# Key pieces issued from a second DMA queue at the start of a fused attention and mixture-of-experts kernel

## The edit

The keys of the six near units 4, 5, 8, 9, 13 and 14 are issued on ScalarE's DMA queue in place of SyncE's, two transfers a unit: units 4 and 5 before the first activation, unit 8 before the exponentials of step 0, unit 9 between their two halves, unit 13 between the halves of step 1, unit 14 after them. On SyncE's queue unit 13 now stands behind the far values of step 1; the buffers and what waits for them are as they were.

```diff
+            def load_half_q(n):
+                load_raw(sp, UNITS[n][0], q, 0, UNITS[n][1])
...
-            for n in range(PAIRS, 2 * PAIRS):
-                load_half(n)
-            load_half(8)
-            load_half(9)
+            load_half_q(4)
+            load_half_q(5)
+            load_half(6)
+            load_half(7)
+            load_half_q(8)
+            load_half_q(9)
             load_half(10)
             load_half(11)
             load_near(0)
             load_far(0)
             load_half(12)
-            load_half(13)
             load_far(1)
-            load_half(14)
+            load_half_q(13)
+            load_half_q(14)
             load_half(15)
...
+            def load_half_k(n):
+                load_raw(act, UNITS[n][0], k, 64, UNITS[n][1])
...
             for g, sub in UNITS[:PAIRS]:
                 load_raw(act, g, k, 64, sub)
+            for n in (4, 5):
+                load_half_k(n)
             act.wait_ge(zeroed, 1)
...
             for g, sub in UNITS[:PAIRS]:
                 copy_q(g, sub)
+            load_half_k(8)
             exps(0, 0)
+            load_half_k(9)
             exps(0, 1)
             for g, sub in UNITS[PAIRS:2 * PAIRS]:
                 copy_q(g, sub)
             exps(1, 0)
+            load_half_k(13)
             exps(1, 1)
+            load_half_k(14)
```

## What the kernel has to compute

```python
batch, n_heads, seq, head_dim = (4, 8, 576, 64)
def _attn_ref(q, k, v):
    window, dilation = 32, 4
    scores = np.matmul(q, k.transpose(0, 1, 3, 2)) / np.sqrt(D)
    mask_plain = (rel >= 0) & (rel < window)                                 # heads 0-3, "near"
    mask_dil = (rel >= 0) & (rel < window * dilation) & (rel % dilation == 0)  # heads 4-7, "far"
    ...
    return np.matmul(softmax(scores), v)
def _moe_ref(x, w_in, w_out):          # x 2304 x 512, w_in 512 x 2048, w_out 2048 x 512
    h = x @ w_in
    return (h * np.cos(h)) @ w_out
def _moe2_ref(x, w_gate, w_noise, noise, w1, w2):   # 8 experts 512 -> 1024 -> 512, top 2
    ...
```

## Where the time went without the edit

| what | value |
|---|---|
| measured time | 1033.39 us |
| profiled execution, its span | 1031.85 us, 1030.1 us |
| TensorE matmul busy, whole span | 987.8 us (96%) |
| VectorE, ScalarE, GpSimd busy | 565.4, 435.8, 350.9 us |
| 0 to 12 us: TensorE busy, ScalarE busy, granted clock | 4.75 us, 3.10 us, 1.00 |
| 12 to 20 us | 4.81 us, 3.74 us, 0.83 |
| 20 to 30 us | 5.74 us, 7.10 us, 0.67 |
| 30 to 40 us | 7.62 us, 3.69 us, 0.50 |
| 40 to 50 us | 9.49 us, 6.01 us, 0.60 |
| 60 to 80 us | 17.47 us, 11.61 us, 0.66; DMA share 1.04 |

### Profiler output for the unedited kernel

How to read it: one execution, slowest core, us unless ns; L and a number is a source line. 1 busy time by engine, 2 the same in 40 slices (tenths; PEclk the granted TensorE clock), 3 DMA queues, 4 the chain that set the end, 5 groups by cost and what they waited for, 6 DMA issues and landing times. The chain is left out here.

```text
span 1030.1 us, 18874 instructions
## 1 busy us (share of the span) xinstructions
PE 987.8 (96%) x6776; PEld 872.9 (85%) x6776; DVE 565.4 (55%) x1166; ACT 435.8 (42%) x1020; POOL 350.9 (34%) x376
## 2 busy tenths in 40 slices
PE   5788799999999999999999999999999999999998
PEld 4676689888988889889888878989898999999896
DVE  3467657657657666576576763434444444424422
ACT  4568546554453454454546633313232333313211
POOL 0347668422222212122222163324151514233241
PEclk8679699999999999999999999999999999999999
DMA  5797226300000000000404352435353442444040
GB/s 139 158 180 177 42 80 201 132 19 2 31 1 0 31 1 0 31 1 26 169 2 143 126 175 86 156 132 172 112 174 125 134 155 86 142 147 159 31 118 29
DMA packets 79400, 98.41 MB, mean 96 GB/s; under 512 B 39299, under 2 KB 51331, under 8 KB 79328
## 3 DMA queue, kind: packets, MB, share of 16 engines
q1 hardware_dynamic: 67344, 65.67, 21.4%
q0 software_dynamic: 10000, 31.15, 9.8%
q10 hardware_dynamic: 1984, 0.62, 0.2%
HBM read 79.35 MB, written 20.07 MB: 97 GB/s over the span
## 5 line engine op out<-in xcount | busy, mean ns | idle before, releaser
L2069 POOL TENSOR_TENSOR g_lo<-gate,g_hi 128x384 fp32r<-128x384 f32 x95 | 97.6, 1028 | 284.0 <-ACT g_hi L1330 284.0
L1390 ACT ACTIVATE uh_hi<-ps 128x306 fp32r<-128x306 f32 (+1 forms) x112 | 47.8, 426 | 274.9 <-PE ps L205 274.9
L203 PE MATMUL ps<-ux_hi,w_lo 128*128 128x306 f32 (+1 forms) x448 | 135.8, 303 | 0.9 <-DVE uh_lo L1777 0.9
L204 PE MATMUL ps<-ux_lo,w_hi 128*128 128x306 f32 (+1 forms) x448 | 136.5, 305 | 0.0
L205 PE MATMUL ps<-ux_hi,w_hi 128*128 128x306 f32 (+1 forms) x448 | 136.0, 304 | 0.0
L203 PE MATMUL ps<-x_hi,w_lo 128*128 128x384 f32 x384 | 134.8, 351 | 0.1
L204 PE MATMUL ps<-x_lo,w_hi 128*128 128x384 f32 x384 | 130.4, 340 | 0.0
L205 PE MATMUL ps<-x_hi,w_hi 128*128 128x384 f32 x384 | 130.3, 339 | 0.0
L1777 DVE SCALAR_TENSOR_TENSOR uh_lo<-ps,uh_hi 128x306 fp32r<-128x306 f32 (+1 forms) x112 | 53.2, 476 | 136.5 <-ACT uh_hi L1390 135.6
L203 PE MATMUL ps<-w_hi,g_lo 128*128 128x512 f32 x288 | 114.0, 396 | 0.5 <-DVE g_lo L1738 0.5
L205 PE MATMUL ps<-w_hi,g_hi 128*128 128x512 f32 x288 | 114.1, 396 | 0.0
(11 more groups left out here) (253 smaller groups left out, 2038.2 us busy)
## 6 DMA issues: line engine op xcount, KB each, us to landing
xT<-in_w SPq DMA_DIRECT2D x32, 1024.0 KB, 6.2
out<-table SPq DMA_DIRECT2D x18, 256.0 KB, 3.8
y_rows<-y_sb SPq DMA_DIRECT2D x6, 768.0 KB, 4.0
y_sb<-in_w_out SPq DMA_DIRECT2D x16, 256.0 KB, 3.1
near_val<-in_v SPq DMA_DIRECT2D x4, 576.0 KB, 7.1
w_raw<-in_w_in SPq DMA_DIRECT2D x4, 512.0 KB, 6.3
y_sb<-in_w_in SPq DMA_DIRECT2D x8, 256.0 KB, 3.0
far_val<-in_v SPq DMA_DIRECT2D x12, 128.0 KB, 5.0
```

Source lines behind the costliest of these rows:

```text
L203: nc.tensor.matmul(psum, s_lo, m_hi, start=start, stop=False)
L204: nc.tensor.matmul(psum, s_hi, m_lo, start=False, stop=False)
L1390: nc.scalar.activation(u_h[0][:, f, piece_at[piece]], psH[:, f % 2, 0:PIECE[piece]], ACT.Relu).then_inc(u_hhi, 1)
L2069: nc.gpsimd.tensor_tensor(g2[1][:, f % 2, :], gate[:, f % 2, :], g2[0][:, f % 2, :], ALU.subtract).then_inc(glo_done, 1)
```

## Expected

A chain of turns, copies, scores, maxima and exponentials, with SyncE's issuing and ScalarE in it, sets the early pace. Scores 2.7 us late against 1.6 saved, less up to 0.5, gave about +0.6 us: 1034.0 us, range 1030.5 to 1037.5.

## Measured

The kernel now needs 0.64% less time.

The changed kernel takes 1026.67 us (median of three, 1026.04 to 1026.73) against 1033.39 us: a ratio of 0.9936, 95% interval 0.9914 to 0.9959. Timed again beside the experiments it took 1024.12 us (six runs, 1022.55 to 1026.88) against 1032.60 us (17 runs): 0.9924, interval 0.9897 to 0.9952. It is faster, by 0.6 to 0.8%; the forecast was 1034.0 us, hardly any change.

What follows compares the result with a forecast made beforehand.

Steps and rivals of the forecast that it cites:

- no change: Whole kernel: total within 0.3% of before, chance 0.58; the point forecast was about +0.6 us.
- The step that failed: On ScalarE: the 7.7 us of issues taken off SyncE are put on ScalarE, unit 8's being free in 3.53 us idle.
- 1.28 us per unit between the halves of the exponentials: Unit 9's issues delay the second half of the exponentials by 1.28 us, and step 2's scores by some 1.3 us.
- step 2's exponentials start near 26.7 us: On ScalarE, behind units 13 and 14: step 2's exponentials start near 26.7 us in place of 23.85.
- 3.9 us of cost: ScalarE, around the exponentials: unit 9 delays by 1.28 us, units 13 and 14 add 2.6 us against 0.95 us of slack.
- step 3's scores 2.7 us late: Scores of step 3 end about 2.7 us late, against 1.6 us saved on the values: net about +1 us.
- the issues ahead of the table load: Start of ScalarE: issues of units 4 and 5, 2.6 us, stand ahead of the table load at 5.88 us.
- the first scores 1.4 us late: Last of four query copies, at 10.00 us, moves by about 1.4 us, and the first scores with it.
- The waits that would go: On TensorE: waits of 0.93 us for unit 11's far keys and 1.59 us for the first values, some 2.5 us.
- as forecast (1.6): Behind step 3's scores: 1.6 us saved on the values, set against scores about 2.7 us late.
- the rest run as before: After the early steps: later key waits give back up to 0.5 us, otherwise nothing changes; total about +0.6 us.
- its rival of 1029.5 us: Slack hides the issues, 2.5 us of waits and a shorter half-clock stretch count; chance of over 0.3% faster: 0.17.

## Afterwards

### Why the prediction was wrong

The forecast was 1034.0 us with 1030.5 to 1037.5, and 0.58 for no change; the changed kernel took 1026.67 and, timed again, 1024.12 us.

**The main cause of the gain is SyncE's issuing time.** Before, SyncE issued with no gap over 0.5 us until 57 us, and the change took twelve issues of 0.64 us, 7.7 us in all, off it. What stood behind them was asked for earlier: the first values, behind eight of the twelve, at 21.57 us in place of 27.85. TensorE's waits of 1.28 and 0.93 us for keys and of 1.59 us for the first values went. The proof is a kernel with all of the change, its keys still on ScalarE's queue, in which SyncE issued 18 tiny transfers where the keys had been. It took 1033.72 us, against 1032.60 us before and 1024.12 us for the change: nothing of the gain was left, though the tiny transfers moved only 128 bytes each. They kept SyncE 0.9 us longer than the keys had, too little to hide a gain of 8.5 us. So it is neither the second queue nor the order of the keys, but SyncE's time.

**The step that failed: an issue on ScalarE's queue was charged as time of ScalarE.** The prediction put 1.28 us per unit between the halves of the exponentials and had step 2's exponentials start near 26.7 us. (A unit is a pair of heads of one batch, half of its rows; its keys take two issues.) In the trace the two issues of unit 9, which stand between the two halves of the first step's exponentials, run from 14.91 to 16.19 us beside the exponentials, and the second half starts 0.06 us later than it would have; step 2's exponentials start at 22.57 us, 1.28 us earlier than before. ScalarE's sequencer issued these transfers while the engine worked through what had been handed to it. Those issues, counted as 3.9 us of cost, were as good as free: the forecast had step 3's scores 2.7 us late, and step 3's maxima came 1.82 us early. These 4.5 us are most of the 7.3 us between the forecast and the first timing; the keys' waits that went are part of them. The Trainium skill (Advanced Engine Details and Errata, Sequencer Loop) says that other engine instructions can be read and queued while the sequencer executes a control instruction. It does not say that a transfer's issue is one; the overlap itself is what the trace shows.

**What was right: the issues ahead of the table load.** They come when nothing is queued for the engine, and the table load moves from 5.88 to 8.56 us. The forecast put the first scores 1.4 us late; they were 0.92 us late (11.51 against 10.59 us). With the keys of units 4 and 5 left on SyncE this cost is not paid, and that kernel gained 0.44% (1029.06 us); with these two alone moved the kernel gained 0.29% (1031.20 us). The early issue is worth more than the delay.

**The waits that would go were named rightly, but a term behind them was put at nothing: the clock.** The 0.93 us for unit 11's keys and the 1.59 us for the first values did go, and from step 3 to 4 the lead grew by 1.65 us, as forecast (1.6). The forecast stopped there and had the rest run as before; a shorter stretch at the half clock stood only in its rival of 1029.5 us, which was still 2.8 us too high. TensorE ran at the half clock (granted 0.50, 1.2 GHz) from 30 to 40 us and at 0.60 from 40 to 50 us before; after, it had 1.00 from 40 to 50 us. The maxima of steps 4 and 5 lie 6.86 us apart at the half clock and 4.40 us apart at the full one, so one step at full clock pays 2.46 us, more than either wait. With extra work in TensorE's idle time and no load moved, the granted clock was 0.84 from 30 to 40 us in place of 0.50. The Trainium skill (TensorE: Matmul & The Clock Gate, What's actually happening) says that the throttled state is the default and activity releases it. The run with extra work agrees with that. Two stretches of the kernel before do not: from 0 to 12 us the granted clock was 1.00 with TensorE busy for 4.75 us, and from 38 to 48 us it was 0.50 with TensorE busy for 9.8 us. So what exactly brings the clock back earlier in the changed kernel stays open.

**The earlier clock alone gives nothing.** The kernel with extra work was 5.35 us ahead of before at step 5 and yet took 1032.98 us against 1032.60: it stood 2.91 and 2.12 us for far values that SyncE had issued no earlier. So the earlier clock pays only where the loads come earlier too. No run had the earlier loads and kept the late clock, so the reverse is not shown. It fits with this that the loss was larger than the wait in the kernel with all keys moved but the first values asked for at 26.94 us: 1030.98 us, a gain of 0.25% where the full change gives 0.76%, though only one wait of 1.63 us came back at that place.

**What stays open.** The lead was 5.93 us at step 5, 9.7 us at step 11 and 4.1 us at step 17: the changed kernel waited 2.46 us for keys at 75 us and ran at the half clock for some microseconds behind that. It was 6.5 us at the last product of attention, with a granted clock of 0.94 from 120 to 140 us against 0.67 before. How much of the final 6.7 to 8.5 us is due to waits and how much to the clock can't be told apart, since each run's clock falls and rises at other times and runs of one kernel lie up to 9.7 us apart.

### What to carry to other kernels

Before pricing a transfer's issue on a compute engine, look whether that engine has instructions queued: behind queued activations two issues (1.28 us together) cost 0.06 us, while four ahead of the table load (2.63 us) moved it by 2.68 us, of which 0.92 us reached the first scores. In a stage with many small transfers, add up the issuing of one queue; if it runs almost without a gap (here to 57 us), issues taken off it move what follows (here 5.3 us of them moved the first values by 6.3 us), and the most urgent thing behind it (here the first values) should stand as far forward as it can. And price a wait in a stage at the half clock by what the steps after it cost at either clock, not by its own length alone.

### What the runs showed of the hardware

The time of an issue on SyncE does not follow its bytes: a transfer of 16 partitions of 8 bytes took 0.51 to 0.58 us (1.52 to 1.73 us for three, once 2.92), one of 64 or 80 KB of keys 0.64 us, the 192 KB of masks 0.44 us, and 576 KB of near values 0.65 us. Now and then an issue is much longer: one of far values took 2.58 us at 45 us of the kernel before. On ScalarE issues ran beside activations that were handed to the engine before them: two, of 0.60 and 0.64 us, moved the exponentials behind them by 0.06 us.

In the kernel with more work for TensorE, the granted clock from 30 to 50 us was 0.84 against 0.50 and 0.60, with work whose result nobody reads; no time was gained by it. In the kernel before, the granted clock stayed at 0.50 from 38 to 48 us while TensorE was busy for 9.8 of the 10 us.
